# Low parts of x shared between VectorE and GpSimd, and the weight units of the first block one step earlier

### What does this kernel compute?

```python
x = attn_out.transpose(0, 2, 1, 3).reshape(4608, 512)
a = x @ w1                       # 512 -> 1024
b = x @ w2
h = a * b @ w3
x2 = h @ w_out                   # the kernel folds w3 @ w_out into w34
logits = x2 @ w_gate             # then the experts
```

### Which lines change?

Seven low parts of the next block's x: VectorE makes B11 and T1 after the product of step 7 (before: ahead of the sums of step 7), then the low part of ab, `gates`, T2 and B21; GpSimd makes B22, T3 and T4 once it sees the first four. `gates` moves from step 7 to behind it, TensorE waits for the slots before P2 of the next block rather than at the end of the block, and the logits are spread otherwise over the steps. In block 0 the units are prepared in the order 4, 5, 6, 7 (before: 5, 4, 6, 7), each one step earlier; their lows stand in two pieces around the sums of a step; and VectorE, not GpSimd, scales and combines the x of block 1. Unit 3 moves from the opening into the first steps of stage 1.

```diff
-LOGITS_AT = (4, 4, 5, 5, 5, 5, 4, 0)
-LAST_LOGITS_AT = (4, 4, 8, 8, 8, 0, 0, 0)
+LOGITS_AT = (3, 4, 5, 6, 6, 5, 3, 0)
+LAST_LOGITS_AT = (5, 5, 8, 8, 6, 0, 0, 0)
-UNIT_AT = {2: 5, 3: 4, 5: 6, 6: 7}
-SUMS_AT = {1: 5, 2: 4, 4: 6, 5: 7}
-RANK = (0, 1, 2, 3, 5, 4, 6, 7)
+UNIT_AT = {2: 4, 3: 5, 4: 6, 5: 7}
+LOWS_AT = {3: 4, 4: 5, 5: 6, 6: 7}
...
+                if before(b, c, 1) and not before(b, c, 3):      # GpSimd, stage 1
+                    unit_low(pool, m, AHEAD - 1, range(4) if not before(b, c, 2) else range(4, NP))
-            for j in range(AHEAD):
+            for j in range(AHEAD - 1):
                 unit_low(pool, m, j)
...
-                if j in (1, 2, 4, 5):                            # ScalarE; VectorE likewise
-                    unit_high(act, m, (1, 2, 4, 5).index(j))
+                if j in (1, 2, 4):
+                    unit_high(act, m, (1, 2, 4).index(j))
+                if not before(b, c, 1):
+                    unit_high(act, m, AHEAD - 1)
...
             def first_turn():                                    # SyncE, block 0
-                load_unit(sp, m, t, 5)
                 sp.wait_ge(x_lo, NP)
                 load_x(sp, m, 1)
                 load_rec(sp, m, 1, 0, rin[:, 0], r_in[0])
                 load_rec(sp, m, 1, 1, rin[:, 1], r_in[1])
                 sp.wait_ge(p_mm[3], 1)
                 load_unit(sp, m, t, 4)
+                load_unit(sp, m, t, 5)
...
+            def last_lows(i):                                    # GpSimd
+                pool.wait_ge(x_lo, NP * i + 4)
+                for n in (B22, T3, T4):
+                    x_low(pool, m, xst, i, n)
-            x_prepared(1)
+            last_lows(1)
             with pool.Fori(1, NB - 1) as i:
                 x_prepared(i + 1)
+                last_lows(i + 1)
                 scatter_ids(i - 1)
...
                     if not has_before(i) and j in UNIT_AT:       # ScalarE
-                        if j == 2:
+                        act.wait_ge(p_mm[3], {2: 1, 3: 1, 4: 3, 5: 4}[j])
+                        if j == 3:
                             act.wait_ge(m["num_done"], 4 * PAIRS)
-                        else:
-                            act.wait_ge(p_mm[3], {3: 1, 5: 3, 6: 4}[j])
-                        if j == 6:
+                        if j == 5:
                             stored(act, m, 3)
                         unit_high(act, m, UNIT_AT[j])
...
+            def first_x(j):                                      # VectorE, block 0
+                if 2 <= j < 6:
+                    c = j - 2
+                    dve.wait_ge(x_in, 192 + 64)
+                    dve.wait_ge(r_in[c % 2], 32 * (c // 2) + 32)
+                    dve.tensor_tensor(raw[c], raw[c], rin[:, c % 2].rearrange("p (t n) -> p t n", t=2), ALU.mult
+                                      ).then_inc(x_norm, 1)
+                if j == 6:
+                    dve.wait_ge(x_norm, 2 * DC)
+                    combine_t3(dve, m, xst)
+                    combine_t1(dve, m, xst, 1)
+                    combine_t2(dve, m, xst, 1)
+                    combine_t4(dve, m, xst, 1)
             def turn(i, more):
                 for j in range(FC):
                     if j >= 1:
                         product_t1(i, j - 1)
-                    if j == 7 and more:
-                        x_lows(i + 1, B11, T1)
+                    if not has_before(i) and j in LOWS_AT:
+                        unit_low(dve, m, LOWS_AT[j], range(3))
                     if has_before(i) or j > 0:
                         sum_c11(dve, m, i, j)
                         sums_c12_c22(dve, m, i, j)
+                    if not has_before(i) and j in LOWS_AT:
+                        unit_low(dve, m, LOWS_AT[j], range(3, NP))
+                    if not has_before(i) and j in UNIT_AT:
+                        unit_sums(dve, m, UNIT_AT[j])
                     if j >= 1:
                         low(i, j - 1)
                     product_t2(i, j)
                     if not has_before(i):
-                        if j in UNIT_AT:
-                            unit_low(dve, m, UNIT_AT[j])
-                        if j in SUMS_AT:
-                            unit_sums(dve, m, SUMS_AT[j])
-                        if j == 3:
+                        if j == 1:
                             inverse(dve, m, B - 1, m["eps_added"])
+                        first_x(j)
                         continue
...
-                    if j == (7 if more else 5):
+                    if j == 5 and not more:
                         gates(i - 1)
...
                 product_t1(i, FC - 1)
                 if more:
-                    x_lows(i + 1, T2)
+                    x_lows(i + 1, B11, T1)
                 low(i, FC - 1)
+                if has_before(i) and more:
+                    gates(i - 1)
                 if more:
-                    x_lows(i + 1, B21, B22, T3, T4)
+                    x_lows(i + 1, T2, B21)
...
                     if j == 0:                                   # TensorE
                         if has_before(i):
                             products_p1_p5(nc, pe, m, i, j)
+                            pe.wait_ge(slots_done, i)
                             product_p2(nc, pe, m, i, j)
...
-                if has_before(i) and more:
-                    pe.wait_ge(slots_done, i)
```

More of the change, by code:

```diff
@@ L251, in set_ready @@
         else:
-            pe.wait_ge(m["wc_lo"], NP * RANK[j] + NP)
+            pe.wait_ge(m["wc_lo"], NP * j + NP)
     elif j not in RESIDENT:
@@ L277, in store_unit @@
 def store_unit(sp, m, j):
-    sp.wait_ge(m["wc_lo"], NP * RANK[j] + NP)
+    sp.wait_ge(m["wc_lo"], NP * j + NP)
     slot = STAGED[j] if j < AHEAD else SLOT_OF[j]
@@ L296, in unit_sums @@
     dve.tensor_tensor(raw[S3], raw[A11], raw[S3], ALU.subtract).then_inc(m["wc_sum"], 1)
-    dve.wait_ge(m["wc_sum"], 4 * RANK[j] + 1)
+    dve.wait_ge(m["wc_sum"], 4 * j + 1)
     dve.tensor_tensor(raw[S2], raw[S1], raw[A11], ALU.subtract).then_inc(m["wc_sum"], 1)
-    dve.wait_ge(m["wc_sum"], 4 * RANK[j] + 3)
+    dve.wait_ge(m["wc_sum"], 4 * j + 3)
     dve.tensor_tensor(raw[S4], raw[A12], raw[S2], ALU.subtract).then_inc(m["wc_sum"], 1)
@@ L308, in unit_high, with unit_low @@
         if k >= S3:
-            act.wait_ge(m["wc_sum"], 4 * RANK[j] + {S3: 2, S1: 2, S2: 3, S4: 4}[k])
+            act.wait_ge(m["wc_sum"], 4 * j + {S3: 2, S1: 2, S2: 3, S4: 4}[k])
         act.copy(split[:, 0, k], plain[:, k]).then_inc(m["wc_hi"], 1)
-def unit_low(eng, m, j):
+def unit_low(eng, m, j, parts_of=range(NP)):
     split, plain = unit_slot(m, j)
-    eng.wait_ge(m["wc_sum"], 4 * RANK[j] + 4)
-    for k in range(NP):
-        eng.wait_ge(m["wc_hi"], NP * RANK[j] + k + 1)
+    eng.wait_ge(m["wc_sum"], 4 * j + 4)
+    for k in parts_of:
+        eng.wait_ge(m["wc_hi"], NP * j + k + 1)
         eng.tensor_tensor(split[:, 1, k], plain[:, k], split[:, 0, k].bitcast(F32), ALU.subtract).then_inc(m["wc_lo"], 1)
@@ L621, in step @@
                     return
+                if c == 3:
+                    store_unit(sp, m, 3)
                 if c == 2:
@@ L680, in _ @@
             store_unit(sp, m, 2)
-            store_unit(sp, m, 3)
             pairs(sp, step)
@@ L893, in _ @@
                 w34_low(j)
-                if j in (1, 2, 4, 5):
-                    unit_sums(dve, m, (1, 2, 4, 5).index(j))
+                if j in (1, 2, 4):
+                    unit_sums(dve, m, (1, 2, 4).index(j))
             def maxima(b, c, g):
@@ L947, in step @@
                     take(dve.tensor_copy, dve, *before_this(b, c, 1), 2)
+                else:
+                    unit_sums(dve, m, AHEAD - 1)
             pairs(dve, step)
@@ L1290, in first_turn @@
                 sp.wait_ge(p_mm[3], 3)
-                sp.wait_ge(m["wc_hi"], NP * RANK[4] + 1)
-                sp.wait_ge(m["wc_sum"], 4 * RANK[4] + 1)
+                sp.wait_ge(m["wc_hi"], NP * 4 + 1)
+                sp.wait_ge(m["wc_sum"], 4 * 4 + 1)
                 load_unit(sp, m, t, 6)
                 sp.wait_ge(p_mm[3], 4)
+                sp.wait_ge(m["wc_hi"], NP * 5 + 1)
+                sp.wait_ge(m["wc_sum"], 4 * 5 + 1)
                 stored(sp, m, 3)
@@ L1414, in x_prepared @@
                 combine_t4(pool, m, xst, i)
+            def last_lows(i):
+                pool.wait_ge(x_lo, NP * i + 4)
+                for n in (B22, T3, T4):
+                    x_low(pool, m, xst, i, n)
             def scatter_ids(i):
-                pool.wait_ge(slots_done, i + 1)
+                pool.wait_ge(slots_done, i + 2)
                 pool.sem_inc(places_seen, 1)
@@ L1761, in _ @@
             dve.sem_inc(lg_done, 2)
+            dve.sem_inc(slots_done, 1)
             count = [0]
@@ L1893, in turn @@
                         choices(i - 1)
-                    if j == (7 if more else 5):
+                    if j == 5 and not more:
                         gates(i - 1)
-                    if j == 5 and not more:
```

(10 more changed lines are left out.)

### What did one profiled run look like?

How to read it: one execution, slowest core, us unless ns; L and a number is a source line. 1 busy time by engine, 2 the same in 40 slices (tenths; PEclk the granted TensorE clock), 3 DMA queues, 4 the chain that set the end, 5 groups by cost and what they waited for, 6 DMA issues and landing times. The chain is left out here.

```text
span 1477.5 us, 34106 instructions
## 1 busy us (share of the span) xinstructions
PE 1439.1 (97%) x9252; PEld 1306.9 (88%) x9253; DVE 1126.3 (76%) x2343; ACT 768.1 (52%) x1812; POOL 565.5 (38%) x714
## 2 busy tenths in 40 slices
PE   9899999999997999999999999999999999999998
PEld 8899999999996899898998989888788878888887
DVE  6588888888866787888878787885877777777553
ACT  5587888788852323233232223324476666665542
POOL 6657666769832021212312122313233333323332
PEclk9999999999998999999999999999999999999999
DMA  7684444453736859797888979685577767775432
GB/s 261 241 169 105 108 102 113 116 151 101 248 98 232 292 177 221 228 233 205 247 175 257 182 220 223 196 240 134 174 225 243 238 214 239 241 224 184 152 129 73
DMA packets 137903, 281.24 MB, mean 190 GB/s; under 512 B 59136, under 2 KB 88576, under 8 KB 133618
## 3 DMA queue, kind: packets, MB, share of 16 engines
q1 hardware_dynamic: 130258, 260.31, 62.7%
q0 software_dynamic: 7584, 20.17, 4.1%
HBM read 217.24 MB, written 64.23 MB: 191 GB/s over the span
## 5 line engine op out<-in xcount | busy, mean ns | idle before, releaser
L199 PE MATMUL bank<-big,xs 128*128 (+1 forms) x2100 | 482.0, 391 | 4.1 <-DVE xs L1934 1.5
L199 PEld LDWEIGHTS bank<-big,xs 128*128 128x128 f32 x2100 | 393.9, 188 | 88.5 <-issue 5.5
L199 PEld LDWEIGHTS bank<-xs,big 128*128 128x128 f32 x3024 | 373.4, 193 | 30.5 <-DVE big L319 11.8
L199 PE MATMUL bank<-xs,big 128*128 128x256 f32 x3024 | 377.9, 285 | 21.3 <-DVE big L319 10.6
L199 PE MATMUL bank<-big 128*128 128x512 f32 (+1 forms) x1632 | 336.0, 349 | 0.0
L199 PEld LDWEIGHTS bank<-big 128*128 128x128 f32 (+1 forms) x1632 | 252.2, 165 | 30.8
L985 PE MATMUL bank<-bigf 128*128 128x66 f32 (+1 forms) x1152 | 150.7, 272 | 4.1 <-ACT bigf L770 4.1
L1408 POOL TENSOR_TENSOR arena<-arena,rin 128x512 f32<-128x512 f32 x32 | 46.1, 1450 | 276.0 <-DMA rin<-rec_scratch 203.2
L985 PEld LDWEIGHTS bank<-bigf 128*128 128x128 f32 x1152 | 144.8, 194 | 5.1 <-issue 4.4
L388 ACT COPY evict<-bank 128x256 f32<-128x256 f32 x72 | 26.9, 373 | 233.5 <-PE bank L199 233.5
L770 ACT ACTIVATE bigf<-arena 128x256 f32<-128x256 f32 (+1 forms) x320 | 110.3, 399 | 52.2 <-DVE arena L913 46.0
(11 more groups left out here) (227 smaller groups left out, 1831.5 us busy)
## 6 DMA issues: line engine op xcount, KB each, us to landing
big<-w_scratch SPq DMA_DIRECT2D x51, 1792.0 KB, 11.0
arena<-we SPq DMA_DIRECT2D x32, 1024.0 KB, 5.9
arena<-h_scratch SPq DMA_DIRECT2D x148, 128.0 KB
kqraw<-kq SPq DMA_DIRECT2D x32, 576.0 KB, 3.9
h_scratch<-xsf SPq DMA_DIRECT2D x36, 512.0 KB
w_scratch<-big SPq DMA_DIRECT2D x7, 1792.0 KB, 7.6
xT_scratch<-arena SPq DMA_DIRECT2D x32, 288.0 KB
rows_scratch<-arena SPq DMA_DIRECT2D x36, 256.0 KB
```

The source lines that it names most:

```text
L199: ins = nc.tensor.matmul(out, left[a], right[b], start=first and n == 0, stop=last and n == 2, **more)
```

### What were the times without the change?

| what | value |
|---|---|
| time, median of 3 (lowest, highest) | 1480.09 us (1478.67, 1480.89) |
| the profiled execution: its time, its span | 1479.28 us, 1477.5 us |
| TensorE busy | 1439.1 us, 97% |
| VectorE, ScalarE, GpSimd busy | 1126.3, 768.1, 565.5 us |
| mean granted clock of TensorE | 0.991 |
| a low part of x (128x512): VectorE, mean of 56 | 684 ns |
| a low part of x (128x512): GpSimd, mean of 7, block 0's x | 1,486 ns |
| scaling x by the reciprocal (128x512): GpSimd, mean of 32 | 1,450 ns |

### What was predicted before the run?

TensorE, busy for 97% of the span, was taken to bound the stretches touched. First block -13 and +4 us, middle blocks -8, sum -17, and 1 us back for small waits: 1464 us, range 1456 to 1475.

### Did it help?

Slower: a run takes 4.6% more time than it did.

| | kernel before | changed kernel |
|---|---|---|
| time, median of 4 (lowest, highest) | 1479.38 us (1478.0, 1480.89) | 1548.43 us (1542.38, 1551.06) |
| ratio to before, 95% interval | | 1.0461 [1.0428, 1.0493] |
| span of the profiled execution | 1477.5 us | 1546.9 us |
| mean granted clock of TensorE | 0.991 | 0.970 |
| TensorE busy | 1439.1 us, 97% | 1447.0 us, 94% |

A forecast was written before the change was run, and what follows sets the result against it.

The forecast's parts named there:

- the sum: Whole kernel: -13 + 4 - 8 = -17 us, and 1 us back for small waits, giving 1464 us.
- two kinds of wait are in reach: TensorE waits: 10.6 us for low halves of weight units in the first block, 8.7 us for blocks' last C22 sum.
- First block, 13 us gained: First block: 10.6 us of waits for weight lows and 2.6 us of slow matmuls were expected to go.
- 4 given back: First block: ScalarE waits for unit 4's load before evicting P1, VectorE gets eight 0.7 us x operations; 4 us lost.
- Middle blocks, 8 us: Two low parts moved behind step 7's product: about 1.2 us of each wait for the sums goes, 8 us in all.
- GpSimd's three low parts are hidden: Block ends: 1.5 us each, the last ending about 3 us before TensorE reads T4, so they are hidden.
- Unit 3 moved into the attention stage for nothing: Opening and attention stage: priced at nothing, as the opening loses what that stage gains.
- The way to the other side that I named: GpSimd slows VectorE's slot chain, TensorE stands 2 us in seven blocks, first block stalls on unit 4: 1484 us; slower 0.05.
- 1 us for small waits: Unplaced allowance in the sum: 1 us given back for small waits.

### Why was the prediction wrong?

I forecast 1464 us (1456 to 1475) and the changed kernel took 1548.4. What decided it was in no term of the sum.

The main cause: VectorE stood still for want of its own instructions at each of the six jumps back of its loop over blocks 1 to 7 (from the loop's last instruction to its first). The change made the loop body six instructions shorter but put 14 more ahead of it, so that it stood at instructions 755 to 1016 of VectorE's program instead of 741 to 1008. The packets of DMA queue 14, which carry instructions, are of 8 KB, 128 instructions each, and the runs put the boundaries between such pieces at 759, 887 and 1015. A loop within three pieces jumped back at no visible cost; a loop that touched four had to fetch anew, five more packets a jump, 59 instead of 29 in all. TensorE waited 79.2 us in six pieces for the VectorE sum L411, and behind the first stall, after 14 us without a matmul, TensorE's granted clock was 0.76 (571.5 to 583.7 us); in the changed kernel freed of stalls it was 1.00 over the same products (556.9 to 569.1 us). There 78 matmuls took 12.15 us, where 9.66 is the pace of 42 in 5.20 us. Shown three ways: the kernel before with seven idle instructions (waits already satisfied) ahead of that loop took 1552.7 us, with six 1482.3; the changed kernel with four idle instructions ahead of the loop, so that it lay within three pieces, ran at 0.9858 of the kernel before [0.9831, 0.9885], with 20 at 1461.6 us; and moved on by a further 107 instructions, so that it touched four pieces again, it took 1562.5. The runs with six, seven and 127 are single ones; the differences are of 70 us and more. That VectorE waited for the packets themselves shows at the first jump: it went on 1.9 us after the packet that started at 557.06 us had ended, and 1.9 us after the one of 568.96.

The Trainium skill ("Runtime: NRT & Kernel Launch", section "Instruction fetch mechanics") says that a taken branch whose target is not in the window of instructions held by the engine forces a fetch before execution goes on; the trace agrees, with 6.55 and 10.88 us of "issue" idle behind the first jump and 30 more instruction packets. The same section gives blocks of 16 KiB; for VectorE the trace here shows packets of 8 KB, and the measurement decides.

Point by point:

- "TensorE bounds the stretches, and two kinds of wait are in reach": right of the kernel before. What failed is the step from there to the total: the sum (-13 + 4 - 8 + 1) counted work and waits, and put the arrival of VectorE's own instructions at nothing without a reason, although the change moved the whole program behind its edits. The runs showed about 89 us there.
- First block, 13 us gained (TensorE's wait for the low halves of weight units and the slow matmuls behind it) and 4 given back, 9 net: right. Block 1 began at 488.9 us instead of 498.3, 9.4 earlier. The give-back has the cause that was named: two waits of TensorE for ScalarE's eviction, 2.8 us, while ScalarE stood before the load of unit 4 (4.97 us at 441.3).
- Middle blocks, 8 us from putting two low parts behind the product of step 7: right in kind and nearly in size. That part alone on the kernel before gave a ratio of 0.9958 [0.9942, 0.9974], 6 us; undone in the changed kernel, without stalls, it cost about 9, a difference of ratios taken on two chips.
- GpSimd's three low parts are hidden: right. They took 3.8 us at the end of a block, 1.3 each and not 1.5. Without stalls, the ratio with all seven on VectorE was 0.9862, with three on GpSimd 0.9860: the sharing brought and cost nothing that can be measured (the intervals are of 0.3 to 0.4% to each side).
- Unit 3 moved into the attention stage for nothing: nearly, though by no run of its own. The products of block 0 behind the end of stage 1 began at 427.30 us instead of 426.47, 0.8 later.
- The way to the other side that I named, slots late before P2 because GpSimd slows the small chain: the slowing is there (three operations of 0.17 us each, with all low parts on VectorE, took 0.92, 1.21 and 1.22 us beside GpSimd), but it stayed hidden: at the first jump 42 matmuls from P1 on, with P2 among them, ran without a gap. Nor did the first block stall on the load of unit 4 beyond the 2.8 us above. The slower time came by another mechanism, and 64 us beyond the 1484 that I gave for this one.

So the sum, -16 us with its 1 us for small waits, held for the change itself: without the stalls it measured -20 us (ratio 0.9860) on one chip and -21 us (0.9858) on another. The forecast failed by a term of about +89 us (1.0461 - 0.9858 of 1480), 15 us a jump. Most of it is the wait of TensorE, 13.2 us a jump on the average; the slow matmuls behind it cost 2.5 us at the first jump, the one where I worked them out.

Open: why VectorE stands for 6 to 11 us each time. The packets ahead of the two restarts took 0.3 to 0.9 us each. The one that ended the second gap started only at 568.96 us, 8.7 us after VectorE's last operation, so most of that gap lies ahead of the transfer. The view of stretches gives for the two gaps of VectorE at the first jump (start and end, length, busy time of TensorE, its weight loads, VectorE, ScalarE and GpSimd, granted clock, share of the DMA engines, which adds the times of their packets and can pass 1, and GB/s):

```profile
553.30:559.80 6.50, 4.10 (x34) 3.87 (x32) 0.00 (x0) 2.23 (x6) 4.07 (x4) 1.00 1.19 382
559.80:571.00 11.20, 0.00 (x0) 0.00 (x0) 0.42 (x1) 0.00 (x0) 0.00 (x0) 0.52 0.22 45
```

The first gap, with all DMA engines busy, would fit a fetch that queues behind data; the second and longer one, with 22% of them busy, hardly does. No run changed that traffic alone. How the engine holds and drops pieces was not tested beyond three against four, nor why the boundaries lie at 759 and not at a multiple of 128.

### What carries over to other kernels?

When an edit changes how many instructions stand ahead of or in a long loop, compare the instruction queues of the two pages and look for "issue" idle on the same engine at each jump back, before you explain the difference by the work that moved. If the counts of instruction packets differ by a multiple of the number of jumps, shift the loop by a few idle instructions and measure again: here four turned a loss of 4.6% into a gain of 1.4%. An experiment that undoes a part can also move the code behind it, so it needs a partner that moves the code alone; without one, taking the low parts off GpSimd would have proved the wrong cause.

### What did the runs show of the hardware?

- A VectorE loop of 261 to 267 instructions jumped back without extra instruction packets when it lay within three pieces of 128, and stalled at each jump when it touched four. With its last instruction at 1014 there were 29 packets and 1482 us, at 1015 59 packets and 1553 us.
- The stalls cost 10 us a jump in the kernel before with ten more instructions, 12 with seven, 15 in the changed kernel. At the first jump of the changed kernel VectorE was idle for 6.5 and 10.9 us, and the packets of 8 KB that came ahead of its restarts took 0.3 to 0.9 us each on the DMA engines.
- Beside GpSimd's subtractions of 128x512, 1.3 us each, three of VectorE's smallest operations slowed: the update of the token numbers, 128x4, took 1.22 us instead of 0.17. A reduction of 128x32 to 128x4 in the same stretch did not (0.19 us).
